# Reordering the first attention and the first quad of a fused attention and two-MoE kernel

### Which function is being tuned?

```python
# per chunk of 32 queries, B=4, H=8, S=768, D=64
scores = scale * q_c @ concat(mem_k, k[l_start:r_end]).T
a = exp(scores - max(scores)); a = a / (sum(a) + 1e-9)
out_c = a @ concat(mem_v, v[l_start:r_end])
# x = out as 3072 tokens x 512
y = ((sigmoid(x @ w_gate) * (x @ w_val)) @ w_out)        # d_ff = 1536
h = y @ w_in                                              # d_ff = 2048
g = (a0 + a1*h + a2*h^2 + a3*h^3) / (1 + |b0||h| + |b1|h^2 + 1e-6)
result = g @ moe2_w_out
```

### What does the change do?

Scores of unit 1 come directly behind those of unit 0. In the first attention ScalarE's splits move to new places behind the copies of outputs (3 and 4), and VectorE's low parts move on by about one place, the last one of chain 1 behind the attention. In the first quad of each stage the snapshot of bank R comes before the load of the sigmoid's table. In the very first quad VectorE takes the splits and value 3 in another order. The work itself stays the same.

```diff
@@ ScalarE, quad_a, i == 0
                     split_x(s, T4, 1)
+                    snapshot(cg, 2)
                     nc.scalar.preload_act_table_set("sigmoid_and_others")
-                    snapshot(cg, 2)
@@ ScalarE, attention
                     if p:
                         stage_x(b - 2)
+                        at(p, 3)
                     copy_turned(a)
...
                     stage_x(a)
+                    at(p, 4)
@@ ScalarE, at_start
-                if p == 0 and place == 2:
+                if (p, place) == (0, 2):
                     split_w(0, 0)
-                elif p == 1:
-                    split_w(0, 1 + place)
-                elif p == 2 and place == 0:
+                elif (p, place) == (1, 3):
+                    split_w(0, 1)
+                    split_w(0, 2)
+                elif (p, place) == (1, 4):
+                    split_w(0, 3)
                     split_w(1, 0)
-                elif p == 2 and place == 1:
+                elif (p, place) == (2, 3):
                     split_x(0, B11)
-                elif p == 2:
                     split_w(1, 1)
+                elif (p, place) == (2, 4):
                     split_x(0, B21)
-                elif p == 3 and place < 2:
-                    split_w(1, 2 + place)
-                elif p == 3:
+                    split_w(1, 2)
+                elif (p, place) == (3, 3):
+                    split_w(1, 3)
+                elif (p, place) == (3, 4):
                     split_x(0, T2, 0)
                     split_x(0, T1, 0)
                     split_x(0, B22, 0)
-                elif p == 4:
+                elif (p, place) == (4, 0):
@@ VectorE, quad_a, u == 0
                 else:
+                    split_w(cg + 2, 0)
+                    split_wout(n + 3)
                     chain_sum(cv, 1)
-                    split_w(cg + 2, 0)
+                    split_w(cg + 2, 1)
                     value(u, 1)
                     chain_sum(cv, 2)
-                    split_w(cg + 2, 1)
                     value(u, 2)
-                    split_wout(n + 3)
-                    split_hid(u, 0)
+                    value(u, 3)
                     split_w(cg + 2, 2)
                     split_w(cg + 2, 3)
+                    split_hid(u, 0)
                 split_hid(u, 1)
-                value(u, 3)
+                if u:
+                    value(u, 3)
@@ VectorE, last_operands
                 split_x(s, T3, 0)
+                if s == 0:
+                    split_w(1, 3)
                 token_sum(s, T1, 1)
@@ VectorE, at_start
-                if p == 1 and place == 0:
-                    split_w(0, 0)
-                    split_w(0, 1)
-                elif p == 1:
-                    split_w(0, 1 + place)
-                elif p == 2 and place:
-                    split_w(1, place - 1)
-                    if place == 2:
-                        split_x(0, B11)
-                elif p == 3 and place == 0:
+                if p == 1:
+                    split_w(0, place)
+                elif (p, place) == (2, 0):
+                    split_w(0, 3)
+                elif (p, place) == (2, 1):
+                    split_w(1, 0)
+                elif (p, place) == (2, 2):
+                    split_x(0, B11)
+                elif (p, place) == (3, 0):
                     split_x(0, B21)
-                elif p == 3 and place == 1:
-                    split_w(1, 2)
+                elif (p, place) == (3, 1):
+                    split_w(1, 1)
                     token_sum(0, T1, 0)
                     token_sum(0, T2, 0)
-                elif p == 3:
-                    split_w(1, 3)
+                elif (p, place) == (3, 2):
+                    split_w(1, 2)
@@ TensorE, attention
                     scores(a)
+                    if b == 1:
+                        scores(b)
                     if p:
                         turn(b - 2)
                     fill(p, 0)
                     if p:
                         weigh_values(b - 2)
                     fill(p, 1)
-                    scores(b)
+                    if b > 1:
+                        scores(b)
```

More of the change, by code:

```diff
@@ L661, in at_middle @@
                 def at_middle(p, place):
+                    if place > 2:
+                        return
                     if p == 0 and place == 0:
```

### Where does the old version spend its time?

How to read it: one execution, slowest core, us unless ns; L and a number is a source line. 1 busy time by engine, 2 the same in 40 slices (tenths; PEclk the granted TensorE clock), 3 DMA queues, 4 the chain that set the end, 5 groups by cost and what they waited for, 6 DMA issues and landing times.

```text
span 1169.3 us, 20841 instructions
## 1 busy us (share of the span) xinstructions
PE 1150.3 (98%) x7962; PEld 946.3 (81%) x7962; DVE 923.9 (79%) x1419; ACT 750.6 (64%) x1224; POOL 122.6 (10%) x150
## 2 busy tenths in 40 slices
PE   7899999999999999999999999999999999999998
PEld 6778888778888877888888888888888888888887
DVE  5775676786667678667767898988988988988987
ACT  3565555555555555555556787877877867867875
POOL 2033222003323100332200000000000000000000
PEclk9999999999999999999999999999999999999999
DMA  7512321662132175322137200200200200200000
GB/s 259 163 45 73 134 81 60 206 196 96 58 134 82 59 219 201 117 73 91 63 95 274 72 1 1 73 1 1 73 0 0 72 0 0 72 0 0 37 1 36
DMA packets 40720, 94.05 MB, mean 80 GB/s; under 512 B 4288, under 2 KB 4288, under 8 KB 40640
## 3 DMA queue, kind: packets, MB, share of 16 engines
q1 hardware_dynamic: 40640, 92.95, 23.9%
HBM read 80.35 MB, written 12.58 MB: 79 GB/s over the span
## 4 chain that ended last, share of the span: by engine, by line
PE 94%; DVE 3%; ACT 1%; DMA 1%; issue 1%; SPq 0%; ACTq 0%; DVEq 0%
PE ps_h L1243 9%; PE ps_h L1245 9%; PE ps_h L1250 9%; PE ps_h L1398 7%; PE ps_h L1399 7%; PE ps_h L1403 7%; PE ps_y L1436 7%; PE ps_y L1442 7%; PE ps_y L1438 7%; PE ps_y L1322 5%; PE ps_y L1327 5%; PE ps_y L1323 4%; PE ps_h L1225 2%; PE ps_h L1201 1%; PE ps_y L1311 1%; PE ps_h L1211 1%
## 5 line engine op out<-in xcount | busy, mean ns | idle before, releaser
L1243 PE MATMUL ps_h<-xop,wop 128*128 128x512 f32 x484 | 189.4, 391 | 2.7 <-ACT probs_t L507 2.0
L1245 PE MATMUL ps_h<-xop,wop 128*128 128x512 f32 x484 | 189.0, 391 | 0.0
L1250 PE MATMUL ps_h<-xop,wop 128*128 128x512 f32 x484 | 149.5, 390 | 0.0
L1398 PE MATMUL ps_h<-x_split,weights 128*128 128x512 f32 x384 | 149.4, 389 | 0.0
L1399 PE MATMUL ps_h<-x_split,weights 128*128 128x512 f32 x384 | 149.4, 389 | 0.0
L1436 PE MATMUL ps_y<-weights,hid 128*128 128x512 f32 x360 | 140.0, 389 | 0.0
L1438 PE MATMUL ps_y<-weights,hid 128*128 128x512 f32 x360 | 140.0, 389 | 0.0
L871 DVE TENSOR_TENSOR wop<-rawp,wop 128x448 fp32r<-128x448 f32 x144 | 89.0, 647 | 39.6 <-ACT wop L494 39.6
L750 ACT ACTIVATE tmp<-ps_h 128x512 f32<-128x512 f32 x96 | 57.1, 595 | 92.5 <-PE ps_h L1403 92.5
L892 DVE TENSOR_TENSOR x_raw<-ps_h,probs_t 128x512 f32<-128x512 f32 x70 | 48.1, 686 | 81.8 <-PE ps_h L1250 81.5
L1243 PEld LDWEIGHTS ps_h<-xop,wop 128*128 128x128 f32 x484 | 91.2, 188 | 23.1 <-issue 2.4
(11 more groups left out here) (103 smaller groups left out, 2280.9 us busy)
## 6 DMA issues: line engine op xcount, KB each, us to landing
rawp<-wgv_l SPq DMA_DIRECT2D x36, 512.0 KB, 3.8
oraw<-wo_l SPq DMA_DIRECT2D x72, 256.0 KB, 4.0
unit<-v_l SPq DMA_DIRECT2D x24, 512.0 KB, 5.1
unit<-k_l SPq DMA_DIRECT2D x24, 368.0 KB, 4.1
unit<-q_l SPq DMA_DIRECT2D x24, 256.0 KB, 3.3
x_stage<-y_dram SPq DMA_DIRECT2D x6, 1024.0 KB, 5.8
out<-stage SPq DMA_DIRECT2D x24, 256.0 KB, 2.3
braw<-wb_l SPq DMA_DIRECT2D x11, 512.0 KB, 6.1
```

Source lines behind the costliest of these rows:

```text
L1243: nc.tensor.matmul(dst, w_h[k], xop[:, m, 0, k, :], start=first and k == 0, stop=False, skip_group_check=True)
L1245: nc.tensor.matmul(dst, w_l[k], xop[:, m, 0, k, :], start=False, stop=False, skip_group_check=True)
L1250: last = nc.tensor.matmul(dst, w_h[k], xop[:, m, 1, k, :], start=False, stop=k == 1, skip_group_check=True)
L1398: nc.tensor.matmul(dst, lhs(c, 0), x_split[:, 0, c, :], start=(c == 0), stop=False)
```

### How long did it take before?

| | before |
|---|---|
| time, median of 3 | 1173.45 us (1172.87 to 1174.68) |
| profiled execution | 1171.25 us, span 1169.3 us |
| PE (TensorE) busy | 1150.3 us (98%) |
| PEld (weight load) busy | 946.3 us (81%) |
| DVE (VectorE) busy | 923.9 us (79%) |
| ACT (ScalarE) busy | 750.6 us (64%) |
| POOL (GpSimd) busy | 122.6 us (10%) |
| chain that ended last | PE 94%, DVE 3%, ACT 1%, DMA 1%, issue 1% |

### What happened to the run time?

Faster: a run takes 0.65% less time than it did.

The changed kernel takes 1165.9 us (median of 10 runs, 1162.70 to 1170.43), beside 1174.33 us for the kernel before (10 runs, 1171.16 to 1179.07). The ratio is 0.9935, 95% interval 0.9917 to 0.9952: 7.6 us faster by the ratio (5.6 to 9.7), while the two medians differ by 8.4 us. The profiled execution took 1164.63 us, its span 1162.7 us, 6.6 us less than before. Measured again on another occasion, the ratio was 0.9941 (0.9919 to 0.9962).

A forecast was written before the change was run, and what follows sets the result against it. TensorE was taken to bound the kernel nearly everywhere, with only waits in the first 90 us removable. Terms: 4.5 - 1 + 0.7 + 2 + 1.4 = 7.6, less about 0.6: 7 us, so 1166.5 us, range 1162.5 to 1171.0.

The forecast's parts named there:

- New places of the splits: First attention, 24 to 40 us: softmax and output copies no longer wait for splits; about 4.5 us gained.
- Scores of unit 1 early: Opening attention: scores directly behind unit 0's remove no TensorE work and delay the first turn; 1 us lost.
- Gaps that the profile puts down to issue: Opening attention: TensorE's gaps put down to issue were expected to stay, with no gain from them.
- Snapshot ahead of the table load: First quad: the new order removes a wait of 0.67 us, entered in the sum as 0.7 us.
- the low part behind the attention: VectorE's low part moved behind the first attention: about 0.6 us taken off the gain.
- Value 3 earlier: First quad: value 3 ahead of two splits lets ScalarE snapshot in time, removing a wait of 2.02 us.
- 1.4 us of low clock: 80 to 88 us: clock at 0.83 of full speed; the 1.4 us lost expected to go if TensorE doesn't pause.

### Why the prediction came out right

The forecast was 1166.5 us with 1162.5 to 1171.0 as its range; the kernel took 1165.9 us. **The main cause is the new places of the weight splits in the first attention: they no longer hold up a softmax or a copy of outputs, so that TensorE's waits for normalized probabilities fell from 2.9 to 0.5 us and its gaps behind copies of outputs from 2.4 us to none, and this attention takes 38.18 us from its first turn to its last weighing where it took 42.80; with the splits put back at their old places the kernel was 4.2 us slower than the changed one.** The gap of about 1.4 us in front of the scores of unit 6 stands in all four traces with the old places and in none of the ten with the new ones. The rest comes from the first quad, where a wait of 2.02 us and the low clock behind it are gone; its old order alone, put back, cost 2.3 us by the ratios and 3.1 us by the medians.

Term by term, in the two profiles:

- New places of the splits: 4.5 us were forecast between first turn and last weighing, 4.62 us were measured. The size was an estimate from 5.3 us of idle time, not a sum of waits, and alone in the kernel before, these places brought 2.5 us (0.7 to 4.3). The forecast named the softmax of a pair's second unit as what waits for a split; of VectorE's four waits (0.63, 1.84, 1.16 and 1.73 us) the longest stood there, and the other three in front of normalizations.
- Scores of unit 1 early: a loss of 1 us was forecast, and the first turn came 1.25 us later. As a row that was right; as a price of this part it was wrong. With the scores alone moved back the kernel took 1168.48 us, 3.1 us longer than with them (2.3 us by the ratios), though its first turn was 1.4 us earlier. And two kernels whose first turn came 2.3 to 2.9 us earlier, by less filler or by filler inside the wait for keys, weren't faster (1167.50 and 1167.85 us). The step that failed is to take a delay of the first turn for a delay of the whole: the third unit's turn starts at 21.67 us before and 21.69 us after. How the early scores pay is open. What the traces show is that, with the new places, TensorE stands still for 3.5 to 3.8 us in the weighings of units 0 to 2 when the scores are at their old place (three traces), and not at all when they are early and the filler is as in the changed kernel (five traces).
- Gaps that the profile puts down to issue were to stay. Two of the five in the first attention went, 1.02 us ahead of the scores of unit 4 and 1.36 us ahead of those of unit 6. They ended 0.1 us behind a copy of outputs by ScalarE that these scores wait for, so they were waits of the relay; together they are half of the 4.62 us. The other three came to 2.6 us; at such places the changed kernel has 2.5 us in its first profile and 4.5 us in its second.
- Snapshot ahead of the table load, less the low part behind the attention: 0.7 less 0.6 us were forecast. From the last weighing to the first product of the third chain (the first one behind the first quad's own two) it takes 18.72 us before and 18.69 us after; the wait of 0.67 us for the snapshot became one of 0.58 us for a sum.
- Value 3 earlier: a wait of 2.02 us and 1.4 us of low clock were to go. From the third chain's first product to the low part of the hidden values it takes 13.88 us before and 9.98 us after, 3.9 us less: the wait, and about 1.7 us of low clock, as 0.3 us of it already lay before 80 us. With the old order put back, the wait of 2.03 us and a granted clock of 0.79 of full speed behind it returned together.

In the profiles the terms add up, but part of the match is luck. The new places carried gaps that were expected to stay, the early scores were priced with the wrong sign, and the time to start from was low: the median of the first three runs of the kernel before, 1173.45 us, lies 0.9 us under that of all ten, 1174.33 us. So a forecast of 7 us came out within 0.6 us of the measured time beside a measured gain of 7.6 us.

Whether the parts help each other is not clear of the noise. Alone in the kernel before, by the ratios, the new places gave 2.5 us, the early scores 0.5 and the new order of the first quad 0.7 us (the last two with zero inside their intervals), 3.7 us together, with about 3 us to either side, where the whole gives 7.6 us (6.9 us when measured again). Taken out of the changed kernel one at a time, they cost 4.2, 2.3 and 2.3 us, 8.8 us together. Part of the gain comes by the granted clock. In the kernel before its mean over an execution was 0.9950 (82 runs), in the changed one 0.9976 (10 runs) and 0.9986 (7 runs), but 0.9937 with the first quad alone, 0.9952 with the early scores alone and 0.9958 with the new places alone. Among the 82 runs of the kernel before, 39 with a clock of 0.996 or more took 1171.76 us on average and 43 with 0.995 or less 1174.63 us, about 0.73 us for each thousandth. By that slope, an estimate, the higher clock of the changed kernel is worth 1.9 to 2.6 us of its 7.6, and the lower clock of the kernel with the splits put back (0.9949) 2.7 of its 4.2 us. In all traces the low clock lies in the first 100 us, among the pauses that the change shortens; behind 104 us the granted clock is 1.00. That the parts help each other by way of the clock fits these numbers, but no run set the clock by itself, so it is argued and not shown. The Trainium skill, "TensorE: Matmul & The Clock Gate", section Part 1: The HAM clock gate, has TensorE's clock at 1.2 GHz when the array has been idle and at 2.4 GHz when it has been kept busy. By that rule the trace agrees: behind the wait of 2.02 us the profile before has 0.83 of the full clock, and without the wait 1.00. Not every pause lowers it: pauses of 1.02, 1.30 and 1.12 us in the kernel before, at 26 to 35 us, left it at 1.00 up to 40 us.

### What carries over to other kernels?

In a relay of engines, look up what the engine that carries the chain waits for in the middle of it. Here VectorE waited 5.4 us in four waits for splits that ScalarE made only then, as both halves stood in the same place between two steps of the chain, and ScalarE's own splits stood in front of copies that the next scores need. With ScalarE's half behind its hand-over and VectorE's half one place later, both kinds of wait went, the largest part of the gain. An idle stretch put down to issue can still be such a wait: compare its end with the end of what the program waits for there. A pause of TensorE can cost more than its own length where the clock falls behind it (2.02 us and then 1.7 us more). Undo each part of a change by itself before calling it a loss: without the part that delays the first step by 1.25 us, the kernel was 2.3 to 3.1 us slower.

### What did the runs show of the hardware?

Apart from the two gaps that end with a copy of outputs, TensorE stands still at fixed points of its program, waiting for nothing that the profile shows. In the kernel before such gaps come after 37 of unit 1's 64 weighing matmuls (0.69 us) and after 20 of unit 2's (0.75 us), and later after 60 matmuls of unit 5's scores (1.12 us). In between the first two lie 27 + 6 + 64 + 4 + 6 + 20 = 127 matmuls, and also 127 from the one in unit 5's scores to the place after 43 matmuls of unit 6's, where the second profile of the changed kernel has 1.74 us. With shorter filler ahead they moved to 51 and 34, again 127 apart. The gaps lasted 0.2 to 3.1 us. Their size changes from one trace to the next while their places stay: in four traces of kernels with the same TensorE program and the same loads it was 1.14 to 1.96 us in unit 5's scores and 0 to 1.74 us in unit 6's. In the one of them that has no gap in unit 6's scores, these ran at the low clock (1.34 us for 64 matmuls, 0.86 us at full clock). The changed kernel still has 3.0 us of such gaps in one profile and 4.8 us in the other. The Trainium skill, "Runtime: NRT & Kernel Launch", Instruction fetch mechanics, says that an engine's instructions are refilled in blocks of 256 and that crossing a block is mostly hidden. By the first half the trace agrees within two, as 127 matmuls with their weight loads are 254 instructions, and the page of the profile doesn't count those for semaphores; that the gaps are such crossings is inferred from this alone. If they are, the second half doesn't hold here, and the measurement decides. What sets the length of a gap stays open: of the two runs that moved loads, neither gave a size outside what kernels with unmoved loads show by more than 0.4 us.
